# Strassen's seven-product scheme for the expert up products of a fused delta-rule, mixture-of-experts and feed-forward kernel

**Trace summary.** How to read it: one execution, slowest core, us unless ns; L and a number is a source line. 1 busy time by engine, 2 the same in 40 slices (tenths; PEclk the granted TensorE clock), 3 DMA queues, 4 the chain that set the end, 5 groups by cost and what they waited for, 6 DMA issues and landing times.

```text
span 2308.2 us, 37762 instructions
## 1 busy us (share of the span) xinstructions
PE 2251.9 (98%) x14783; PEld 1383.7 (60%) x15003; DVE 1034.5 (45%) x2051; ACT 951.3 (41%) x1839; POOL 1258.3 (55%) x1193
## 2 busy tenths in 40 slices
PE   5899999999999999999999999999999999999999
PEld 4767777776555555555555555555555555555555
DVE  5977777774433343343334334433433432323232
ACT  4565556555433333233333333333333345434333
POOL 6777676762265554465555455555655575444432
PEclk9999999999999999999999999999999999999999
DMA  3134333332431321121132122122211310000001
GB/s 112 56 117 131 117 112 126 111 113 93 152 110 51 87 82 53 30 87 51 51 86 83 51 53 85 52 63 74 87 51 51 105 31 8 28 14 14 14 23 60
DMA packets 127936, 165.84 MB, mean 72 GB/s; under 512 B 6864, under 2 KB 72848, under 8 KB 127760
## 3 DMA queue, kind: packets, MB, share of 16 engines
q1 hardware_dynamic: 127760, 163.42, 22.9%
HBM read 126.07 MB, written 37.32 MB: 71 GB/s over the span
## 4 chain that ended last, share of the span: by engine, by line
PE 74%; issue 0%; ACT 0%; POOL 0%; DVE 0%; DMA 0%; SPq 0%; ACTq 0%; DVEq 0%
PE bank L1504 41%; PE bank L1477 30%; PE bank L233 2%; DMA w_raw<-in_moe_w 0%; PE bank L1416 0%; PE bank L1405 0%; POOL w_lo L1341 0%; PE bank L1517 0%; POOL w_hi L1335 0%; POOL h_lo L1366 0%; ACT h_raw L1609 0%; ACT h L1602 0%; ACT h_hi L1601 0%; ACT L1581 0%; DVE route L1717 0%
## 5 line engine op out<-in xcount | busy, mean ns | idle before, releaser
L1366 POOL TENSOR_TENSOR h_lo<-h_out,h_hi 128x512 bf16<-128x512 f32 x480 | 607.1, 1283 | 784.3 <-ACT h_hi L1601 784.3
L1601 ACT CAST h_hi<-h_out 128x512 fp32r<-128x512 f32 x480 | 297.6, 620 | 864.8 <-DVE h_out L1665 815.2
L1504 PE MATMUL bank<-h_hi,w_hi 128*128 128x512 f32 x1440 | 372.6, 407 | 0.5 <-issue 0.5
L1504 PE MATMUL bank<-h,w_lo 128*128 128x512 bf16 x1400 | 367.4, 379 | 2.1
L1504 PE MATMUL bank<-h_lo,w_hi 128*128 128x512 bf16 x1399 | 361.6, 380 | 2.8
L1665 DVE SCALAR_TENSOR_TENSOR h_out<-bank,w_raw 128x512 f32<-128x512 f32 x260 | 179.9, 692 | 368.3 <-PE bank L1477 274.7
L1504 PEld LDWEIGHTS bank<-h_hi,w_hi 128*128 128x128 f32 x1440 | 270.8, 188 | 69.1 <-issue 1.0
L1602 ACT CAST h<-h_out 128x512 bf16<-128x512 f32 x480 | 296.0, 617 | 0.0
L1687 DVE TENSOR_TENSOR x_sum<-x_sum,bank 128x512 f32<-128x512 f32 x216 | 147.4, 686 | 305.6 <-PE bank L1504 305.6
L1504 PEld LDWEIGHTS bank<-h,w_lo 128*128 128x128 bf16 x1440 | 141.0, 98 | 169.8
L1504 PEld LDWEIGHTS bank<-h_lo,w_hi 128*128 128x128 bf16 x1440 | 131.5, 98 | 172.7 <-issue 31.4
(11 more groups left out here) (154 smaller groups left out, 3257.7 us busy)
## 6 DMA issues: line engine op xcount, KB each, us to landing
w_raw<-in_moe_w SPq DMA_DIRECT2D x50, 768.0 KB, 5.2
h_early<-h_out SPq DMA_DIRECT2D x124, 256.0 KB, 2.4
h_raw<-h_early SPq DMA_DIRECT2D x31, 1024.0 KB, 5.4
w_raw<-route_dram SPq DMA_DIRECT2D x96, 256.0 KB, 4.8
kq_t<-in_kq_rows SPq DMA_DIRECT2D x48, 256.0 KB, 2.8
kv<-in_kv_cols SPq DMA_DIRECT2D x24, 384.0 KB, 3.7
w_raw<-in_moe_w_in SPq DMA_DIRECT2D x4, 768.0 KB, 4.5
w_raw<-in_moe_w_out SPq DMA_DIRECT2D x4, 768.0 KB, 4.4
```

The source lines that it names most:

```text
L1366: pool.tensor_tensor(h_lo[:, s % 2, f, :], gated[:, n % 2, :], h_hi[:, s % 2, f, :].bitcast(F32), ALU.subtract).then_inc(pool_lo, 1)
L1504: m = pe.matmul(bank[:, 4 + kc, :], w, g_in, start=n + f == 0, stop=n == PARTS - 1 and f == FC - 1)
L1601: act.copy(h_hi[:, s % 2, f, :], gated[:, n % 2, :]).then_inc(act_h, 1)
```

**Starting point.**

| what | value |
|---|---|
| time, median of 3 runs | 2311.61 us (2307.99 to 2312.11) |
| the profiled execution | 2310.28 us, its span 2308.2 us |
| TensorE busy, whole span | 2251.9 us (98%) |
| DVE, ACT, POOL busy, whole span | 1034.5, 951.3, 1258.3 us |
| 1000 to 1300 us: TensorE, DVE, ACT, POOL busy | 298.49, 112.19, 100.22, 157.38 us of 300 |
| 600 to 1990 us: waits listed for TensorE's matmuls | 1.8 us in all |
| granted TensorE clock | 0.997 mean |

**Reference program.**

```python
def _moe_ref(x, w_gate, w1, w2) -> np.ndarray:
    ...
    for e in range(E):
        h = np.maximum(x @ w1[e], 0.0)
        ye = h @ w2[e]
        out += P[:, e:e + 1] * ye
    return out.astype(np.float32)
...
def _moe2_ref(x, w_in, w_out) -> np.ndarray:
    h = x @ w_in
    g = h * (1.0 / (1.0 + np.exp(-1.702 * h)))
    return (g @ w_out).astype(np.float32)
```

**Patch.** For half experts 1 to 15, blocks 2, 3 and blocks 4, 5 are worked on as pairs. An item "quad" is two feature tiles (j picks which two) by two blocks. Contraction tiles 0 and 1 against the two feature tiles and two token blocks form a 2x2x2 block product, done with seven products in place of eight; contraction tile 2 is done directly, with four. Each product is still three matmuls, so a quad has 33 up matmuls. Two quads replace two units. Sums of weights (on POOL, from the raw weights, split by ACT and POOL) and sums of tokens (on DVE, once, during half expert 0, split by ACT and DVE) feed five of the seven products. ACT copies two products out of PSUM, DVE and POOL form running sums, and DVE adds each output's last part (`quad_out`) and then applies relu and routing weight from SBUF (`quad_weighted`). `quad_up` weaves in the down product of the item before it in six pieces. The high parts of the weights move from POOL to ACT. One more loaded pass, block 1 of half expert 3, joins the ones worked out early (32 loaded blocks), and the order of the blocks in half expert 0 and in the first feed-forward part changes.

```diff
-    return alone + both + [(1, (1,)), (2, (1,)), (0, (1,))]
+    return alone + both + [(1, (1,)), (2, (1,)), (0, (1,)), (3, (1,))]
...
+        def items_of(hn):
+            if 0 < hn < FFN0:
+                first, second = ("quad", hn, (2, 3)), ("quad", hn, (4, 5))
+                return [(*first, 0), (*first, 1), ("load", hn, (0,), 0),
+                        (*second, 0), (*second, 1), ("load", hn, (1,), 0)]
+            order = {0: (2, 3, 4, 0, 5, 1), FFN0: NEXT_ORDER}.get(hn, range(NB))
...
             def _(pool):
...
+                def running_sum_c12(s):
+                    q = QUADS.index(s)
+                    pool.wait_ge(dve_post, 2 * q + 1)
+                    pool.wait_ge(act_prod, 2 * q + 2)
+                    wait(pool, dve_out, 4 * q - 2)
+                    pool.tensor_tensor(u_c12, u_run, u_c22, ALU.add).then_inc(pool_post, 1)
+                def running_sum_c22(s):
+                    q = QUADS.index(s)
+                    pool.wait_ge(dve_post, 2 * q + 2)
+                    pool.tensor_tensor(u_c22, u_run, u_c22, ALU.add).then_inc(pool_post, 1)
...
+                    if KIND[s] == "quad":
+                        gated_low(s, 0)
+                        running_sum_c12(s)
+                        weights_of(hn + 1, k)
+                        running_sum_c22(s)
+                        for i in range(1, FC):
+                            gated_low(s, i)
...
             def _(pe):
...
+                def quad_up(s):
...
+                    T1, T2, T4, T3 = range(4)
+                    p1, p2, p3 = (w(0, 0), x(0, t0)), (w(1, 0), x(1, t0)), (ws(4), x(1, t1))
+                    p4, p5, p6, p7 = (w(1, 1), xs(T4)), (ws(1), xs(T1)), (ws(2), xs(T2)), (ws(3), xs(T3))
+                    r11, r12 = (w(2, 0), x(2, t0)), (w(2, 0), x(2, t1))
+                    r21, r22 = (w(2, 1), x(2, t0)), (w(2, 1), x(2, t1))
...
+                    wait(pe, dve_out, 4 * q - 3)
+                    big(BA, p2)
+                    big(BA, r11, start=False)
+                    wait(pe, dve_post, 2 * q)
+                    big(BE5, p5)
+                    wait(pe, dve_out, 4 * q)
+                    big(BB, p1)
+                    little(BB, p1).then_inc(pe_prod, 1)
+                    little(BE5, p5).then_inc(pe_prod, 1)
+                    little(BA, p2, stop=False)
+                    little(BA, r11).then_inc(pe_m1, 1)
+                    down_pieces(s - 1, (0, 1))
+                    pe.wait_ge(act_prod, 2 * q + 1)
+                    big(BB, p6)
+                    big(BCC, p3)
+                    big(BCC, r12, start=False)
+                    little(BB, p6).then_inc(pe_prod, 1)
+                    little(BCC, p3, stop=False)
+                    little(BCC, r12).then_inc(pe_m1, 1)
+                    down_pieces(s - 1, (2,))
+                    pe.wait_ge(act_prod, 2 * q + 2)
+                    big(BE5, p7)
+                    big(BD, p4)
+                    big(BD, r21, start=False)
+                    little(BE5, p7).then_inc(pe_prod, 1)
+                    little(BD, p4, stop=False)
+                    little(BD, r21).then_inc(pe_m1, 1)
+                    down_pieces(s - 1, (3,))
+                    pe.wait_ge(dve_post, 2 * q + 1)
+                    big(BB, r22)
+                    little(BB, r22).then_inc(pe_m1, 1)
+                    down_pieces(s - 1, (4, 5))
...
-                for s in range(len(UNITS)):
-                    if s + 1 in COMPUTED:
-                        up(s + 1)
-                    down(s)
+                for s in range(len(ITEMS)):
+                    after = KIND[s + 1] if s + 1 < len(ITEMS) else "none"
+                    if after == "quad":
+                        quad_up(s + 1)
+                        continue
+                    if after == "one":
+                        up(s + 1)
+                    if KIND[s] == "quad":
+                        quad_down(s)
+                    else:
+                        down(s)
...
             def _(dve):
...
+                def running_sum(s, n):
...
+                    dve.tensor_tensor(u_run, u_run, bank[:, (BB, BE5)[n], :], ALU.add).then_inc(dve_post, 1)
+                def quad_out(s, i):
...
+                    dve.tensor_tensor(gated[:, n % 2, :], (u_run, u_c12, u_run, u_c22)[i],
+                                      bank[:, (BA, BCC, BD, BB)[i], :], ALU.add).then_inc(dve_out, 1)
+                def quad_weighted(s, i):
...
+                    dve.scalar_tensor_tensor(out=gated[:, n % 2, :], in0=gated[:, n % 2, :], scalar=0.0,
+                                             in1=weight[:, load % RING, :], op0=ALU.max, op1=ALU.mult
+                                             ).then_inc(dve_g, 1)
...
+                    if after == "quad" and KIND[s] == "quad":
+                        quad_out(s + 1, 0)
+                        quad_weighted(s + 1, 0)
+                        add(s, 0)
+                        add(s, 1)
+                        running_sum(s + 1, 0)
+                        add(s, 2)
+                        quad_out(s + 1, 1)
+                        running_sum(s + 1, 1)
+                        quad_weighted(s + 1, 1)
+                        quad_out(s + 1, 2)
+                        quad_weighted(s + 1, 2)
+                        add(s, 3)
+                        quad_out(s + 1, 3)
+                        quad_weighted(s + 1, 3)
+                        add(s, 4)
+                        add(s, 5)
...
+                    elif KIND[s] == "quad":
+                        weighted(s + 1, 0)
+                        add(s, 0)
+                        weighted(s + 1, 1)
+                        add(s, 1)
+                        add(s, 2)
+                        weighted(s + 1, 2)
+                        add(s, 3)
+                        weighted(s + 1, 3)
+                        add(s, 4)
+                        add(s, 5)
```

More of the change, by code:

```diff
@@ L1224, in build @@
[L1224 to L1227, removed]
+        def items_of(hn):
[4 more added lines that the diff above has]
+            order = {0: (2, 3, 4, 0, 5, 1), FFN0: NEXT_ORDER}.get(hn, range(NB))
+            return [("load" if (hn, b) in EARLY_UNITS else "one", hn, (b,), 0) for b in order]
@@ new lines, in build @@
+        NEXT_AFTER = {1: (2, 3), 2: (0,), 4: (4, 5), 5: (1,)}
+        NEXT_ORDER = [b for k in sorted(NEXT_AFTER) for b in NEXT_AFTER[k]]
+        ITEMS = [item for hn in range(HALVES) for item in items_of(hn)]
+        KIND = [item[0] for item in ITEMS]
+        COMPUTED = [s for s, kind in enumerate(KIND) if kind != "load"]
+        LOADED = [s for s, kind in enumerate(KIND) if kind == "load"]
+        QUADS = [s for s, kind in enumerate(KIND) if kind == "quad"]
+        LAST_EXPERT = (FFN0 - 1) * NB
@@ new lines, in build, with sums_of, adds_before, computed_before @@
+        SUMS = ((1, 0), (2, 1), (4, 0), (3, 1))
+        BA, BB, BCC, BD, BE5 = 0, 1, 2, 3, 7
+        T_SUMS = 8
+        T_OPS = [0, 3, 5, 7, 10, 13, 15, 17, 20]
+        def ups_before(hn):
+            return sum(s < hn * NB for s in COMPUTED)
+        def sums_of(s):
+            return 2 * KC if KIND[s] == "quad" else KC
+        def adds_before(s):
+            return sum(sums_of(r) for r in range(s))
+        def computed_before(s):
+            u = COMPUTED.index(s)
+            return COMPUTED[u - 1] if u > 0 else None
@@ L1229, in build, with weight_loads, last_user, next_blocks @@
+        def weight_loads(s):
+            _, _, blocks, j = ITEMS[s]
+            return range(s - j, s - j + len(blocks))
+        def last_user(load):
+            return load + 1 if KIND[load] == "quad" and ITEMS[load][3] == 0 else load
+        def next_blocks(s):
+            return NEXT_AFTER.get(s - LAST_EXPERT, ())
+        def t_place(c, n):
+            pair, which = n // 4, n % 4
+            return x_block(c, 0, 3 + 2 * pair) if which == 3 else x_block(c, which, pair)
         ROUTING = iter(range(IN_ATTENTION, EARLY))
@@ L1358, in low2, with low1 @@
-                def low2(hn):
[L1359 to L1371, removed]
+                def low1(hn):
+                    pool.wait_ge(act_whi, 2 * hn - 1)
+                    pool.tensor_tensor(w1_lo[hn % 2][:, :, :], w1_next[:, :, :], w1_hi[hn % 2][:, :, :].bitcast(F32),
+                                       ALU.subtract).then_inc(pool_w, 1)
@@ new lines, in piece, with piece_ready @@
+                def piece(s, i):
+                    kind, _, _, j = ITEMS[s]
+                    if kind == "quad":
+                        t, kc = i // KC, i % KC
+                        return kc, i, [(2 * j + m, 2 * m + t) for m in range(2)], True, True
+                    kc, half = i // 2, i % 2
+                    return kc, kc, [(2 * half + m, 2 * half + m) for m in range(2)], half == 0, half == 1
+                def piece_ready(s, i):
+                    kc, at, pieces, first, last = piece(s, i)
+                    if s % NB == 0:
```

(34 more changed lines are left out.)

391 lines of the change are left out of this document (290 added, 101 removed).

**Estimate beforehand.** The prediction took TensorE to bound the expert stage: 2311.6 us before, less 39.8 for 180 matmuls saved, plus 17 of waiting at loaded blocks, gave 2289 us, range 2270 to 2314.

**Outcome.** Slower: a run takes 3.0% more time than it did.

| kernel | median | range | ratio to before |
|---|---|---|---|
| before | 2310.95 us | 2307.99 to 2312.11 (4 runs) | |
| changed | 2380.97 us | 2379.52 to 2381.89 (4 runs) | 1.0305, 95% interval 1.0293 to 1.0317 |

A forecast was written before the change was run, and what follows sets the result against it.

The forecast's parts named there:

- TensorE bounds the stage, and a matmul less is worth 0.221 us: Expert stage: TensorE almost without a gap, other engines with room; 180 matmuls less at 0.221 us save 39.8 us.
- Waiting: Where a loaded block follows a quad: TensorE waits 0.3 to 1 us at 30 places, 9 to 30 us, likeliest 17.
- quad behind quad would be just covered: Between two quads: the product needed last ends 2.7 us before the quad does, just covering DVE's work behind it.
- A routing from SBUF: DVE in a quad: four of 16 operations, now from SBUF, at 0.947 us on average; 12 us of 15.2 in all.
- POOL's two sums as load: POOL in a quad: two sums of about 1.28 us beside four low parts, with no engine full but the order tight.
- The banks: Down product before a loaded block: it starts at once and reuses banks whose adds stand last in DVE's queue; 0.3 to 1 us.
- The strongest way to the other side: DVE's SBUF operations and POOL's sums block each other: 0.7 us a quad, 1 us a loaded block, 2344 us; slower: 0.13.

**Why the prediction was wrong.**

The prediction was 2289 us with a range of 2270 to 2314; 2381 us was measured. The main cause: DVE's operations with both inputs in SBUF and POOL's operations hold each other up, so DVE comes late, twice by about 1.06 us at each loaded block and once by 0.6 or 1.1 us in the quads of each pair, to banks that TensorE wants back at once. With the results of a quad's four additions left in PSUM, so that the routing reads its input there and not from SBUF, the kernel took 2311.2 us, 70 us less.

**TensorE bounds the stage, and a matmul less is worth 0.221 us.** Right. 180 matmuls less were priced at 39.8 us. A quad of 69 matmuls was forecast at 15.25 us; undisturbed ones took 15.1 to 15.5. With the work behind a quad's products cut to 16 of 512 columns the kernel took 2300.8 us, though TensorE still had all its matmuls, so the seven-product order itself was not the loss.

**Waiting: forecast 17 us, 0.3 to 1 us at each of 30 loaded blocks.** This is the step that failed, in size and in where. Half experts 1 to 15 took 1259.2 us. Before, they took 1202.3; less 8.0 for the pass that moved out and 39.8 saved, they should take 1154.5. So 104.7 us were lost, 3.5 us for each of the 30 pairs, where 17 had been forecast. About 87 us of them are late starts for banks: 59 in the two halves of the loaded blocks (1.06 and 1.08 us in one period of the trace), about 61 us, and 29 in the quads (1.14 us in that period), about 25 us, where the forecast had said that quad behind quad would be just covered. With the routing reading PSUM and the down product finished tile by tile, together, the same matmuls took 1162.9 us, so at most 8.4 us of the loss lie in TensorE's own order.

**A routing from SBUF was priced at 0.947 us.** That was the mean over loaded tiles in the kernel before, where DVE had over half its time free and such a routing often ran beside an idle POOL. A mean taken at one overlap was carried to another. In the quads it was 1.089 us, and one in eight took over 2.5 us, behind a 3.49 us operation on POOL; of loaded tiles the mean rose to 1.53 us, which the forecast did not touch at all; and POOL's second running sum took 1.68 us where its neighbours need 1.28. That the length is blocking and not work is shown by the run with 16 columns: the routing took 0.17 to 0.18 us when POOL was idle at its start, and otherwise ended 0.02 to 0.04 us behind an operation of POOL and took up to 3.11 us; the mean was 0.973 us. With its input in PSUM the routing took 0.690 us on 512 columns and the running sum 1.289. With the addition's waits left as they were, moving the operand alone still gave 62 of the 70 us. The Trainium skill, "SBUF — State Buffer", section "Who interferes with whom", says that a VectorE instruction with two SBUF inputs contends with a GpSimd instruction that reads SBUF, that the port pair they share is an exclusive lock, and that the order of issue decides which of them blocks. The trace agrees: the 2.80 us routing began inside POOL's operation and ended 0.54 us behind it, a routing that began 0.11 us ahead of POOL's next operation kept its 0.68 us while POOL's took 1.17 for 0.73, and operations with one PSUM input stayed at 0.67 to 0.69 us.

**The chain through POOL was left out.** The forecast counted POOL's two sums as load, not as links. The last addition of a quad waits for the second sum, and at times for a low part behind it, and these stood behind 3.5 us of weight work. With the weight work moved behind the low parts the kernel took 2335.5 us, 46 us less. The quads' routing was as slow as ever (1.073 us), and TensorE's listed waits for the quads' additions fell from 20.5 to 1.2 us; but the routing of loaded tiles fell from 1.53 to 1.17 us, so the chain may be only a part of the 46 us.

**The banks.** The forecast named the right place, that the down product ahead of a loaded block "reuses banks whose adds stand last in DVE's queue", but gave it 0.3 to 1 us once, and it was about 1.06 us twice. With TensorE's order alone altered, so that each output tile is finished before the next begins, the kernel took 2317.1 us, 64 us less. So neither contention nor order is the whole: most of DVE's lateness comes from the first, and it hurts because of the second. Each cure alone takes back nearly all of the loss, and they overlap: both together gave 2284.7 us, not the 2247 of their sum. This version, with the scheme kept, beats the kernel before by 1.1% (ratio 0.9893, 0.9876 to 0.9909). That it lies close to the 2289 us forecast for the change does not bear the forecast out: no wait for an add or a quad's addition is listed in it, so the 17 us are not there, and what it has instead, 8.4 us in half experts 1 to 15 and 3.6 us ahead of them, was not in the sum.

**The strongest way to the other side** was named as this mechanism, with 72 us of waiting and 2344 us, and given 13% for anything slower. It put 0.7 us at every quad and 1 us at every loaded block; measured were 25 us, not 42, in the quads, and 61 us, not 30, in the loaded blocks, as each of these has two late starts. The mechanism was right and the sum still too small by about 33 us.

Not settled: why POOL's weight work put last costs 12 us once the routing reads PSUM (2323.1 against 2311.2 us), and 5.5 us more before half expert 1, of which a wait of 3.65 us for POOL's low part is listed. The extra early pass alone cost the kernel before 6.7 us, with a wait of 5.22 us for ACT where the longest in the changed kernel is 1.5 us.

**What to carry to other kernels.**

When work moves from PSUM to SBUF on DVE, price it with POOL's load at the new place, and look at whether a second SBUF input can stay in PSUM: here that one operand was worth 62 us. Do not trust the mean of an operation that can be blocked: split it by whether the other engine was at work when it began. An engine that is 75% busy on average can still be late at each hand-over; follow the queue to the instruction that frees a bank, with the links through other engines in it. Before giving up a scheme, try which single order change gives the slack back: finishing one output tile before opening the next cost nothing and gave 64 us, and 27 us on top of the other cure.

**What the runs showed of the hardware that was not expected.**

A DVE operation with two SBUF inputs that begins inside an operation of POOL ends a fixed time behind it, and its own size hardly counts: on 16 columns 0.02 to 0.04 us behind in all 153 cases, on 512 columns 0.54 to 0.56 us behind. Begun while POOL is idle it takes 0.17 and 0.68 us. So the means of the two, 0.973 and 1.089 us, lie close together. The blocking costs POOL too: 1.684 us on average with it and 1.289 without, for the same sum.
